# A fused attention and two-expert-layer kernel: small tables after the keys, divisions on GpSimd, a slot every six heads, and first weights fetched earlier

## The chip, the cores and the metric

The kernel runs on one core of one Trainium2 chip. The time is device microseconds for one execution, and the comparison is between the kernel before and the kernel after on the same inputs. TensorE is PE in the profile, VectorE is DVE, ScalarE is ACT, GpSimd is POOL and SyncE, which here only issues DMAs, is SP.

## The reference

```python
# attention: B=2, H=8, S=576, D=64
scores = matmul(q, k.T) / sqrt(D)
mask = scores >= 32nd largest score of the row
attn = softmax(where(mask, scores, -1e9)); attn /= sum + 1e-9
x = (attn @ v) as 1152 tokens x 512
# first expert layer: one expert of 8 per token
logits = x @ w_gate + modality_bias[modality_id]
e = argmax(logits);  gate = softmax(logits)[e]
x = gate * (relu(x @ w1[e]) @ w2[e])         # 512 -> 1024 -> 512
# second expert layer: all 4 experts on every token
p = domain_probs / (sum + 1e-9)
out = sum_e p[:, e] * (relu(x @ w1b[e]) @ w2b[e])
```

## The kernel before, in words

The 1152 tokens are nine tiles of 128 rows; a tile has eight heads, so attention is a list of 72 heads. All engines walk it in steps `p`, one head a step, each engine in its own fixed order. At step `p` PE computes half of a pair's scores (`scores`, L1433), then the product of attention and values of head `p-6` (`att_times_v`, L1445), then turns the attention rows of head `p-5` (`transpose_att`, L1413 and L1415), then what `beside()` gives it for that step. ACT copies the scores (L750), copies the turned rows of head `p-5` (`copy_attT`, L765 and L766) and the finished head `p-6` (`copy_av`, L773), then does its own share of `beside()`, and last the exponent of head `p-2` (L757, L759). DVE finds the 32nd largest score with four `max` and three `match_replace` a head, two heads at a time (`find_thresholds`, L1058, L1067, L1072). POOL applies the mask (`mask`, L637 and L640), except for the last two heads, which DVE masks itself (L1247). The attention rows of head `p-5` that PE turns must have been masked; a score ring of eight lets PE run ahead of DVE.

When all eight heads of a tile are there, DVE divides by the sum (`divide`: `first`, `second`, `third`, the last being L1096), SP stores the tile (`keep_x`), PE turns it (`x_transpose`, at the step that `x_at` names) and computes its routing logits (`x_logits`).

Tiles 0 to 2 are group a. Its tokens are sorted by expert into slots of 128 rows, and five slots (`SPREAD`) are worked through in plain fp32 beside the attention of the later tiles: eight up products of 512 columns (`a_up`, L1524), two sets of four transposes (`a_turn`), eight down products (`a_down`, L1540), and four transposes that turn the next slot's input (`a_x`). Each fp32 product is two rows in the trace. Step `A_START` = 43 begins slot 0 and every `A_STEP` = 7 steps a new one. In step `at+2` ACT applies the relu to the first half of the hidden values (`a_relu_half`, L801), in `at+3` to the second; PE turns the first half in `at+3` and the second in `at+4`; ACT copies the turned halves (`a_copy_hT`, L807) in `at+4` and `at+5`; PE does four down products in each of `at+5` and `at+6`; ACT copies the turned input of the next slot (`a_copy_xT`) in `at+6`. The fifth slot begins at step 71 and ends after the last head. A branch (`guarded`) covers inputs that need more than five slots; this input does not.

Tiles 3 to 8 are group b. Their slots follow the attention: DVE makes the tables (`pick`, `place`, with L1172 and L1176 in it), PE sums token numbers (`sum_tokens`), POOL gathers the rows of slot 0, PE turns them (`turn_slot`), ACT and DVE split them into high and low parts (L925, L1272), and each product is three fp32r ones (`product`, L1388 to L1390). Weights are split the same way: ACT writes the high part (`split_high`, L895), DVE the low one (`split_low`, L1267); POOL writes two of the low parts of the first expert's w1 (L679). SP fetches that w1 when slot 4 of group a has its up products, and its w2 after `a_d`, the store of slot 4 and the first gather. This input gives group b seven slots. Then the second layer runs densely over all tiles.

At the start the four small tables (`w_gate`, biases, modality, probabilities) are fetched from ACT's queue ahead of the keys' use: PE waits for all four before its first transpose and DVE works them up before the low parts of the keys (`key_low`, L1018).

Of the kernel before, what the change touches and what calls it, by code (L numbers as in the profile page):

```python
# [41 lines left out]
def attention_and_experts(nc, q, k, v, modality, w_gate, modality_bias, w1, w2, probs2, w1b, w2b, out, x_dram, y_dram):  # L42
# [24 lines left out]
    with ExitStack() as ctx:  # L67
# [150 lines left out]
        RANKS_AT, TOKENS_AT, A_START, A_STEP, SPREAD = 37, 40, 43, 7, 5  # L218
# [14 lines left out]
        FIRST_AT = HEADS  # L233
# [200 lines left out]
        def _(sp):  # L434
# [66 lines left out]

            def beside():
# [3 lines left out]
                for s in range(SPREAD):  # L506
# [6 lines left out]
                    if s + 1 < SPREAD:  # L513
                        a_load1(s + 1)
                yield from clock.until(1000)
                with sp.If(guarded(sp, GA, SPREAD)):
                    keep_x(T - 1)
                    a_store(SPREAD - 1)
# [12 lines left out]
                    first_up()  # L531
                with sp.Else():
                    sp.wait_ge(a_h, 2 * SPREAD)
                    first_up()
                    keep_x(T - 1)
                    a_store(SPREAD - 1)
                    for s in range(SPREAD, GA.slots):
                        sp.sem_inc(a_stored, 16)
# [5 lines left out]
            for t in range(T):  # L544
                if t == SPLIT:
                    sp.dma_start(k_raw[0:CUT, t], heads(k, 0, t * P, CUT)).then_inc(k_loaded[t], 16)
                    sp.dma_start(k_raw[CUT:P, t], heads(k, 1, 0, P - CUT)).then_inc(k_loaded[t], 16)
                else:
                    sp.dma_start(k_raw[:, t], heads(k, 0, t * P, P) if t < SPLIT else heads(k, 1, t * P - S, P)).then_inc(k_loaded[t], 16)
# [15 lines left out]
            sp.wait_ge(a_d, GA.slots)  # L565
            sp.wait_ge(slot_loaded[0], 16)
            ke = sp.value_load(GB.table_i[0:1, 1, E:E + 1], min_val=1, max_val=E)
            load(expert_of(0), 0, w2_raw, w2, w2_split, w2_loaded)
# [13 lines left out]
        def _(pool):  # L582
# [58 lines left out]

            def a_gather(s):
# [34 lines left out]
            for c in range(2):  # L677
                pool.wait_ge(w1_high, c + 1)
                nc.gpsimd.tensor_tensor(w1l[:, c, :], w1_raw[:, c, :], f32(w1h[:, c, :]), ALU.subtract).then_inc(w1_split, 1)  # L679
# [37 lines left out]
        def _(act):  # L717
            clock = Clock()
            act.dma_start(wg[:, :, :], w_gate.rearrange("(c p) e -> p c e", p=P)).then_inc(small_loaded, 16)
            act.dma_start(mbias[:, :, :], modality_bias.rearrange("(o m) e -> o m e", o=1).broadcast_to([P, 2, E])).then_inc(small_loaded, 16)  # L720
            act.dma_start(mod_i[:, :, :], modality.bitcast(I32).rearrange("(t p two) -> p t two", two=2, p=P)).then_inc(small_loaded, 16)
            act.dma_start(pr[:, :, :], probs2.rearrange("(t p) e -> p t e", p=P)).then_inc(small_loaded, 16)
# [92 lines left out]
            def beside():  # L815
# [186 lines left out]
        def _(dve):  # L1002
# [40 lines left out]
            for t in range(SPLIT + 1):  # L1043
                key_low(t)
# [758 lines left out]
```

## Time and profile before

| | |
|---|---|
| median of 3 runs | 932.89 us (931.22 to 933.59) |
| the profiled execution | 931.97 us, span 930.0 us |
| PE busy | 877.3 us (94%) |
| DVE busy | 561.2 us (60%) |
| ACT busy | 340.0 us (37%) |
| POOL busy | 285.4 us (31%) |
| granted TensorE clock, mean | 0.961 |

Times in the trace count from the start of the span. Attention takes about the first 400 us, group b's slots 421 to 520, the dense layer the rest. A PE row's busy time includes its pipeline, so merged rows overlap a little; differences of start times are used for prices.

### The profile page before, as it was taken

What the parts mean: (1) busy time and instruction counts of PE and PEld (TensorE: products, weight loads), DVE (VectorE), ACT (ScalarE), POOL (GpSimd) and SP (SyncE); (2) the same over time, 40 slices, a digit from 0 to 9 for tenths busy, and PEclk for the clock granted to TensorE, in tenths of its full rate; (3) what the DMA queues carried; (4) which work ended last, traced back from release to release, by engine and by line L of the source; (5) the groups of instructions that cost most, each with busy time, mean ns of one, the idle gap of its engine ahead of it and who ended that gap; (6) DMA issues with size and microseconds to landing.
All of it is one profiled execution on the core that took longest, in us unless ns stands there. A gap on an engine that the chain in (4) does not pass through costs nothing.

```text
span 930.0 us, 13557 instructions
## 1 busy us (share of the span) xinstructions
PE 877.3 (94%) x4883; PEld 729.4 (78%) x4883; DVE 561.2 (60%) x1103; ACT 340.0 (37%) x726; POOL 285.4 (31%) x231
## 2 busy tenths in 40 slices
PE   4899999995999999987999799999999999999998
PEld 3688888874666767745788689989998999889897
DVE  4999999999999999953292523414223422332121
ACT  3545555563656656423381412303121311222010
POOL 7676757655776667222110300000000000000000
PEclk8589999996999999978999999999999999999999
DMA  9130000005333632518174420022002200000001
GB/s 217 44 127 24 1 24 12 12 14 204 110 129 102 213 120 100 202 39 334 51 280 162 153 110 1 2 90 91 1 1 91 90 0 0 0 0 0 34 12 56
DMA packets 49394, 75.60 MB, mean 81 GB/s; under 512 B 24624, under 2 KB 24624, under 8 KB 49328
## 3 DMA queue, kind: packets, MB, share of 16 engines
q1 hardware_dynamic: 42160, 61.09, 19.0%
q0 software_dynamic: 4160, 13.63, 4.5%
q8 instruction: 35, 0.57, 0.3%
q10 hardware_dynamic: 3008, 0.05, 0.2%
q14 instruction: 31, 0.25, 0.1%
HBM read 63.49 MB, written 11.27 MB: 80 GB/s over the span
## 4 chain that ended last, share of the span: by engine, by line
PE 70%; POOL 13%; issue 11%; DMA 2%; DVE 2%; ACT 1%; SPq 0%; PEldq 0%; PEld 0%; POOLq 0%; DVEq 0%; ACTq 0%
PE bank L1388 17%; PE bank L1389 17%; PE bank L1390 17%; POOL att L637 7%; PE bank L1445 5%; PE bank L1524 4%; POOL att L640 3%; PE bank L1540 3%; PE bank L1383 3%; PE bank L1433 2%; PE bank L1415 2%; POOL v_one L598 1%; DMA w_raw<-in_moe_w_dram 1%; PE bank L1413 1%; POOL q_raw L591 1%
## 5 line engine op out<-in xcount | busy, mean ns | idle before, releaser
L637 POOL TENSOR_SCALAR att<-sc,top 128x576 f32<-128x576 f32 x70 | 120.8, 1726 | 115.2 <-DVE top L1072 115.0
L1072 DVE MAX8 top<-work 128x8 f32<-128x576 f32 x216 | 152.1, 743 | 0.1
L1388 PE MATMUL bank<-xT,w1h 128*128 128x384 f32 x384 | 129.3, 337 | 5.3 <-DVE w1l L1267 5.3
L1325 DVE SCALAR_TENSOR_TENSOR hT<-bank,hT 128x384 fp32r<-128x384 f32 x96 | 52.9, 557 | 130.5 <-ACT hT L969 130.1
L1389 PE MATMUL bank<-xT,w1l 128*128 128x384 f32 x384 | 128.9, 336 | 0.0
L1390 PE MATMUL bank<-xT,w1h 128*128 128x384 f32 x384 | 128.9, 336 | 0.0
L969 ACT ACTIVATE hT<-bank 128x384 fp32r<-128x384 f32 x96 | 46.9, 492 | 200.4 <-PE bank L1390 198.8
L1388 PE MATMUL bank<-w2h,hT 128*128 128x512 f32 x288 | 112.3, 390 | 1.2 <-DVE hT L1325 1.2
L1390 PE MATMUL bank<-w2l,hT 128*128 128x512 f32 x288 | 112.2, 390 | 0.0
L1389 PE MATMUL bank<-w2h,hT 128*128 128x512 f32 x288 | 112.2, 389 | 0.0
L1067 DVE MATCH_REPLACE8 work<-top,work 128x576 f32<-128x576 f32 x144 | 106.5, 745 | 0.0
L1445 PE MATMUL bank<-v_one,attT 128*128 128x65 f32 (+3 forms) x800 | 103.7, 280 | 0.8 <-ACT av L773 0.6
L1445 PEld LDWEIGHTS bank<-v_one,attT 128*128 128x128 f32 (+3 forms) x800 | 91.0, 188 | 15.9 <-issue 7.6
L640 POOL TENSOR_TENSOR att<-att,ex 128x576 f32<-128x576 f32 x70 | 99.0, 1414 | 5.8
L1337 DVE SCALAR_TENSOR_TENSOR x_tok<-bank,pr_e,x_tok 128x512 f32<-128x512 f32 x27 | 20.3, 750 | 115.0 <-PE bank L1390 115.0
L1388 PEld LDWEIGHTS bank<-xT,w1h 128*128 128x128 f32 x384 | 72.6, 189 | 6.0 <-DVE w1l L1267 5.7
L765 ACT ACTIVATE attT<-bank 128x512 f32<-128x512 f32 x72 | 43.0, 597 | 90.2 <-PE bank L1415 90.2
L1389 PEld LDWEIGHTS bank<-xT,w1l 128*128 128x128 f32 x384 | 72.5, 189 | 0.3
L1390 PEld LDWEIGHTS bank<-xT,w1h 128*128 128x128 f32 x384 | 72.5, 189 | 0.0
L1553 PE MATMUL bank<-v_one 128*128 128x260 f32 x286 | 71.8, 398 | 0.0
L750 ACT ACTIVATE sc<-bank 128x576 f32<-128x576 f32 x72 | 46.5, 646 | 60.2 <-PE bank L1433 59.9
L1388 PEld LDWEIGHTS bank<-w2h,hT 128*128 128x128 f32 x288 | 54.1, 188 | 12.5 <-DVE hT L1325 1.5
(266 smaller groups left out, 1415.1 us busy)
## 6 DMA issues: line engine op xcount, KB each, us to landing
w_raw<-in_moe_w_dram SPq DMA_DIRECT2D x96, 512.0 KB, 5.9
q_raw<-in_q_dram SPq DMA_DIRECT2D x18, 128.0 KB, 2.6
v_one<-in_v_dram POOLq DMA_DIRECT2D x18, 128.0 KB, 5.7
out_dram<-x_tok SPq DMA_DIRECT2D x9, 256.0 KB, 2.0
k_raw<-in_k_dram SPq DMA_DIRECT2D x8, 256.0 KB, 5.2
y_dram<-zero POOLq DMA_DIRECT2D x2, 1024.0 KB, 6.7
y_dram<-b_ys POOLq DMA_DIRECT2D x7, 256.0 KB, 2.6
x_dram<-x_cur SPq DMA_DIRECT2D x6, 256.0 KB, 6.6
```

What stands on the lines that cost most here:

```text
L637: nc.gpsimd.tensor_scalar(att[:, g % ATR, :], sc[:, g % RING, :], top8[:, g % RING, 3, 7:8], None, ALU.is_ge).then_inc(keep_made, 1)
L640: nc.gpsimd.tensor_tensor(att[:, g % ATR, :], att[:, g % ATR, :], ex[:, g % EXR, :], ALU.mult).then_inc(att_made, 1)
L750: nc.scalar.activation(sc[:, g % RING:g % RING + 2, cols], bank[:, SB:SB + 2, 0:HS], ACT.Copy, scale=float(D) ** -0.5).then_inc(sc_copied, 1)
L969: nc.scalar.activation(hTh(b)[:, f, :], bank[:, HB + f % 4, 0:BW], ACT.Relu).then_inc(h_high, 1)
L1067: nc.vector.match_replace(out=work[:, j, :], in_to_replace=top8[:, g % RING, i, :], in_values=sc[:, g % RING, :] if i == 0 else work[:, j, ...
L1072: nxt = nc.vector.max(out=top8[:, g % RING, i + 1, :], in_=work[:, j, :])
L1325: nc.vector.scalar_tensor_tensor(out=hTl(b)[:, f, :], in0=bank[:, HB + f % 4, 0:BW], scalar=0.0, in1=f32(hTh(b)[:, f, :]), op0=ALU.max, op ...
L1388: nc.tensor.matmul(dst, high_lhs, high_rhs, start=start, stop=False)
L1389: nc.tensor.matmul(dst, low_lhs, high_rhs, start=False, stop=False)
L1390: return nc.tensor.matmul(dst, high_lhs, low_rhs, start=False, stop=stop)
L1445: last = nc.tensor.matmul(bank[r0:r1, AVB, 0:W], attT[0:kk, g % 2, c, r0:r1], v_one[b][0:kk, h, c, :], start=(c == 0), stop=(c == KC - 1))
L1553: nc.tensor.matmul(bank[:, bk, 0:(KC - 1) * W], still[:, 0:P], moving, start=True, stop=True)
```

## The change

- Keys first: SP issues keys 0, 2 and 4, then the small tables, then keys 5 to 8; ACT issues keys 1 and 3. PE no longer waits for the small tables before its first transpose; DVE makes `key_low` of keys 0 to 4 before it works up the tables, and nine small products become one.
- `unread` puts products that nobody reads on PE: 14 before the keys, 8 before the first scores, 14 and 10 around `sum_tokens(GB)`.
- For tiles 0, 1, 3, 4, 5 and 6 the division's last product goes to POOL (`divided`), after the mask of the fifth head of the next tile. `second` on DVE then waits for the tile before.
- `A_STEP` is 6. ACT copies the next slot's turned input in step `at` instead of `at+6` of the slot before, and relu of half 1 and the copy of turned half 0 are both in `at+3`. PE turns half 0 in `at+2`, turns half 1 and does two down products in `at+3`, three in `at+4`, three in `at+5`.
- ACT splits the first expert's w1 at step 73; SP fetches w2 as soon as slot 4 has its down products and is stored. DVE's two w1 low parts lie between the two last divisions. In `place(GB)` token numbers are made before the slot table is finished.
- The first expert of group b is spread at step 66 instead of 72. In the last slot DVE splits w1 before it copies the slot's result.

```diff
-        RANKS_AT, TOKENS_AT, A_START, A_STEP, SPREAD = 37, 40, 43, 7, 5
+        RANKS_AT, TOKENS_AT, A_START, A_STEP, SPREAD = 37, 40, 43, 6, 5
-            return next((t for t in range(T - 1) if p == t * H + (19 if TB <= t < T - 2 else 17)), None)
+            return next((t for t in range(T - 1) if p == t * H + (18, 18, 17, 19, 19, 19, 19, 17)[t]), None)
-        FIRST_AT = HEADS
+        FIRST_AT = HEADS - 6
+        ON_POOL = (0, 1, 3, 4, 5, 6)
...
+            sp.dma_start(k_raw[:, 0], heads(k, 0, 0, P)).then_inc(k_loaded[0], 16)
+            sp.dma_start(k_raw[:, 2], heads(k, 0, 2 * P, P)).then_inc(k_loaded[2], 16)
...
+            def divided(t):
+                pool.wait_ge(norm_step, 2 * t + 2)
+                if t >= 1:
+                    pool.wait_ge(turn_made, turn_use["x", t - 1])
+                    pool.wait_ge(x_kept, t * 16)
+                nc.gpsimd.tensor_tensor(x_cur[:, :].rearrange("p (h d) -> p h d", d=D), av[:, t % 2, :, 0:D],
+                                        rden[:, :].rearrange("p (h o) -> p h o", o=1).broadcast_to([P, H, D]), ALU.mult).then_inc(x_ready, 1)
...
                 mask(g)
+                if g % H == 4 and g // H - 1 in ON_POOL:
+                    divided(g // H - 1)
...
# ACT, beside()
-                a_copy_xT(0)
                 for s in range(SPREAD):
                     at = A_START + A_STEP * s
+                    yield from clock.until(at - (s == 0))
+                    a_copy_xT(s)
                     if s >= 1:
-                        yield from clock.until(at)
                         a_copy_y(s - 1)
                     yield from clock.until(at + 2)
                     a_relu_half(s, 0)
                     yield from clock.until(at + 3)
                     a_relu_half(s, 1)
+                    a_copy_hT(s, 0)
                     yield from clock.until(at + 4)
-                    a_copy_hT(s, 0)
-                    yield from clock.until(at + 5)
                     a_copy_hT(s, 1)
-                    yield from clock.until(at + 6)
-                    if s + 1 < SPREAD:
-                        a_copy_xT(s + 1)
+                yield from clock.until(A_START + A_STEP * SPREAD)
+                a_copy_y(SPREAD - 1)
+                with act.If(guarded(act, GA, SPREAD)):
+                    act.sem_inc(passed, 1)
+                with act.Else():
+                    split_high(0, w1_raw, w1h, w1_loaded, w1_high)
...
# PE, beside()
                     a_up(s, up_parts[6:8])
+                    a_turn(s, 0)
                     yield from clock.until(at + 3)
-                    a_turn(s, 0)
+                    a_turn(s, 1)
+                    a_down(s, (0, 1))
                     yield from clock.until(at + 4)
-                    a_turn(s, 1)
+                    a_down(s, (2, 3, 4))
                     yield from clock.until(at + 5)
-                    a_down(s, (0, 1, 2, 3))
-                    yield from clock.until(at + 6)
                     if s + 1 < SPREAD:
                         a_x(s + 1)
-                    a_down(s, (4, 5, 6, 7))
+                    a_down(s, (5, 6, 7))
...
# PE, start and end of attention
+            def unread(bk, n):
+                for i in range(n):
+                    nc.tensor.matmul(bank[:, bk, 0:P], ident[:, :], ident[:, :], start=True, stop=True)
-            pe.wait_ge(small_loaded, 64)
+            unread(TXB, 14)
...
             more_ranks(GB, GB.tiles - 1, 3)
+            unread(AVB, 14)
             sum_tokens(GB)
+            unread(AVB, 10)
...
# DVE, before the tables and in the last slot
+            split_low(0, w2_raw, w2h, w2l, w2_high, w2_split, (0, 1, 2))
             slot_xT_low(0)
+            split_low(0, w2_raw, w2h, w2l, w2_high, w2_split, (3,))
...
+            def last_slot(s):
+                split_low(ke, w1_raw, w1h, w1l, w1_high, w1_split)
+                copy_y(s - 1)
```

## Rows read from the trace of the kernel before

**Rows 1.** Busy time by stretch: start, end, length, each engine, granted clock, DMA.
```profile
245.00:390.00 145.00, 144.58 (x845) 98.12 (x846) 143.82 (x309) 84.83 (x214) 93.71 (x62) 1.00 0.41 142
```
**Rows 2.** Timeline of the start: start, duration, engine, line, names, count, idle before.
```profile
7.89 3.65 PE L1383 MATMUL bank<-ident,k_raw 128*128 128x128 f32 x16 [7.89 <-DMA pr<-in_moe_domain_probs_dram]
...
16.80 0.61 PE L1433 MATMUL bank<-kTh,qTh 64*128 64x288 f32 x2 [3.00 <-DVE kTl L1018]
...
20.44 1.42 DVE L1058 MAX8 top<-sc 128x8 f32<-128x576 f32 x2 [3.74 <-ACT sc L750]
```
**Rows 3.** Timeline of DVE around one tile's division.
```profile
297.40 0.80 DVE L1096 TENSOR_TENSOR x_cur<-av,rden 128x512 f32<-128x512 f32 x1
298.12 1.41 DVE L1058 MAX8 top<-sc 128x8 f32<-128x576 f32 x2
```
**Rows 4.** Groups by line of POOL: count, busy, mean ns, idle before.
```profile
L591 POOL TENSOR_TENSOR q_raw<-q_raw,q_high 128x512 f32<-128x512 f32 x9 | 11.5, 1282 | 4.4 <-ACT q_high L726 4.4
```
**Rows 5.** Timeline of PE: starts of heads' scores.
```profile
229.81 0.40 PE L1433 MATMUL bank<-kTh,qTh 64*128 64x288 f32 x2
...
286.23 0.40 PE L1433 MATMUL bank<-kTh,qTh 64*128 64x288 f32 x2
...
289.38 0.40 PE L1433 MATMUL bank<-kTh,qTh 64*128 64x288 f32 x2
...
295.53 0.40 PE L1433 MATMUL bank<-kTh,qTh 64*128 64x288 f32 x2
...
302.06 0.40 PE L1433 MATMUL bank<-kTh,qTh 64*128 64x288 f32 x2
...
307.30 0.40 PE L1433 MATMUL bank<-kTh,qTh 64*128 64x288 f32 x2
...
372.77 0.40 PE L1433 MATMUL bank<-kTh,qTh 64*128 64x288 f32 x2
```
**Rows 6.** Timeline of ACT inside one such step.
```profile
285.90 0.60 ACT L765 ACTIVATE attT<-bank 128x512 f32<-128x512 f32 x1 [1.27 <-PE bank L1415]
...
286.66 0.59 ACT L801 ACTIVATE hs<-bank 128x512 f32<-128x512 f32 x1
```
**Rows 7.** Window of PE behind group b's first product; granted clock third from last.
```profile
422.00:424.00 2.00, 2.00 (x7) 0.55 0.94 350
```
**Rows 8.** Timeline from the last attention product to slot 0.
```profile
397.98 1.44 PE L1445 MATMUL bank<-v_one,attT 128*128 128x65 f32 x10
...
403.27 4.73 POOL L679 TENSOR_TENSOR w1l<-w_raw,w1h 128x1024 fp32r<-128x1024 f32 x2 [19.11 <-ACT w1h L895]
...
404.13 1.67 DVE L1172 TENSOR_TENSOR b_cmp_pre<-below,b_counts 128x144 f32<-128x144 f32 x1
...
406.17 1.87 DVE L1176 CAST b_table_i<-b_table 128x18 int32<-128x18 f32 x1
...
413.01 0.17 DVE L1215 CAST b_tok_i<-bank 128x14 int32<-128x14 f32 x1
...
420.85 0.49 PE L1388 MATMUL bank<-w1h,b_xsTh 128*128 128x512 f32 x1 [2.64 <-DVE b_xsTl L1272]
```
**Rows 9.** Timeline of PE and its weight loads in slots 0 to 2.
```profile
432.56 1.12 PE L1383 MATMUL bank<-ident,b_hs 128*128 128x128 f32 x4 [4.36 <-ACT b_hs L939]
...
440.77 0.19 PEld L1388 LDWEIGHTS bank<-w1h,b_xsTh 128*128 128x128 f32 x1
...
453.85 0.19 PEld L1388 LDWEIGHTS bank<-w1h,b_xsTh 128*128 128x128 f32 x1
```
**Rows 10.** Timeline from the last slot to the dense layer.
```profile
516.18 3.90 ACT L895 ACTIVATE w1h<-w_raw 128x1024 fp32r<-128x1024 f32 x4 [1.99 <-issue]
...
519.76 0.69 DVE L1286 COPY b_ys<-bank 128x512 f32<-128x512 f32 x1 [4.63 <-PE bank L1390]
520.37 4.62 DVE L1267 TENSOR_TENSOR w1l<-w_raw,w1h 128x1024 fp32r<-128x1024 f32 x4
...
525.04 0.69 PE L1388 MATMUL bank<-xT,w1h 128*128 128x384 f32 x1 [5.32 <-DVE w1l L1267]
```

More of the change, by code:

```diff
@@ L718, in _ @@
             clock = Clock()
[L719 to L722, printed above, removed]
+            for t in (1, 3):
+                act.dma_start(k_raw[:, t], k[0, :, t * P:t * P + P, :].rearrange("h p d -> p h d")).then_inc(k_loaded[t], 16)
             def round_q(t):
@@ L829, in beside, with split_high @@
                     a_relu_half(s, 1)
+                    a_copy_hT(s, 0)
                     yield from clock.until(at + 4)
-                    a_copy_hT(s, 0)
-                    yield from clock.until(at + 5)
                     a_copy_hT(s, 1)
-                    yield from clock.until(at + 6)
-                    if s + 1 < SPREAD:
-                        a_copy_xT(s + 1)
+                yield from clock.until(A_START + A_STEP * SPREAD)
+                a_copy_y(SPREAD - 1)
[3 more added lines that the diff above has]
+                    split_high(0, w1_raw, w1h, w1_loaded, w1_high)
+            def split_high(kth, raw, high, loaded, done, parts=range(DC)):
+                n = raw.shape[1] // DC
+                for c in parts:
+                    act.wait_ge(loaded[c], kth * 16 + 16)
+                    nc.scalar.activation(high[:, c * n:(c + 1) * n, :], raw[:, c * n:(c + 1) * n, :], ACT.Copy).then_inc(done, 1)
             def a_rare_slots():
@@ L862, in _ @@
             for p in range(STEPS):
-                clock.now = min(p, AV_END - 1)
+                clock.now = p
                 high, low = q_at(p)
@@ L889, in _ @@
                     act.wait_ge(zero_set, 1)
-            def split_high(kth, raw, high, loaded, done, parts=range(DC)):
-                n = raw.shape[1] // DC
-                for c in parts:
-                    act.wait_ge(loaded[c], kth * 16 + 16)
-                    nc.scalar.activation(high[:, c * n:(c + 1) * n, :], raw[:, c * n:(c + 1) * n, :], ACT.Copy).then_inc(done, 1)
             read_rest_of_x()
@@ L1026, in over_t @@
                 return ap2.rearrange("p (o e) -> p o e", o=1).broadcast_to([P, n, E])
+            for t in range(SPLIT + 1):
+                key_low(t)
             step = chain(prn_step)
@@ L1139, in turn_experts @@
                 nc.vector.tensor_copy(first_less[:, :], GB.lidx[:, 0:1]).then_inc(first_seen, 1)
-                yield from clock.until(HEADS - 1.6)
+                yield from clock.until(FIRST_AT - 1)
                 dve.wait_ge(turn_made, turn_use["first", 0])
@@ L1222, in place, with split_low @@
                 dve.wait_ge(g.table_made, 2)
+            def split_low(kth, raw, high, low, high_sem, done, parts=range(DC)):
+                n = raw.shape[1] // DC
+                for c in parts:
+                    dve.wait_ge(high_sem, kth * DC + (c + 1))
+                    nc.vector.tensor_tensor(low[:, c * n:(c + 1) * n, :], raw[:, c * n:(c + 1) * n, :],
+                                            f32(high[:, c * n:(c + 1) * n, :]), ALU.subtract).then_inc(done, 1)
             def beside():
@@ L1228, in beside @@
                 yield from place(GA, 1, clock.until(TOKENS_AT - 1.8))
-                yield from clock.until(HEADS - 4)
-                yield from pick(GB, 0, GB.tiles - 2, 1)
+                yield from clock.until(FIRST_AT - 3)
+                yield from pick(GB, 0, GB.tiles - 3, 1)
             work_beside = beside()
@@ L1251, in _ @@
                 pass
-            for _ in pick(GB, GB.tiles - 2, GB.tiles - 1, 2):
+            for _ in pick(GB, GB.tiles - 3, GB.tiles - 1, 2):
                 pass
@@ L1258, in _ @@
             pick_last(GB)
-            for _ in place(GB, 3):
+            for _ in place(GB, 4):
                 pass
-            def split_low(kth, raw, high, low, high_sem, done, parts=range(DC)):
-                n = raw.shape[1] // DC
-                for c in parts:
-                    dve.wait_ge(high_sem, kth * DC + (c + 1))
-                    nc.vector.tensor_tensor(low[:, c * n:(c + 1) * n, :], raw[:, c * n:(c + 1) * n, :],
-                                            f32(high[:, c * n:(c + 1) * n, :]), ALU.subtract).then_inc(done, 1)
             def slot_xT_low(s):
@@ L1660, in _ @@
             q_transposes(0, "ql")
+            unread(SB, 8)
             pe.wait_ge(k_high, SPLIT + 1)
@@ L1663, in _ @@
             for p in range(STEPS):
-                clock.now = min(p, AV_END - 2)
+                clock.now = p
                 high, low = q_at(p)
```

103 lines of the change are left out of this document (59 added, 44 removed).

## The prediction

> **What bounds the kernel now.** I read first the windows by stage, then the waits, then the timeline of each engine, and the chain of waits last. From 245 to 390 us both PE (144.58 of 145 us) and DVE (143.82) are busy without a gap, at a granted clock of 1.00 [rows 1]. Two engines at 100% don't say which one sets the pace; PE's steps do. From the scores of head 43 to those of head 71 the trace has 142.96 us [rows 5], and the step's parts add up to just that. A step with one set of turned hidden values takes 3.15 us (286.23 to 289.38), one with four down products 6.15, the same with the next slot's input turned 6.53, one with three up products 5.24 [rows 5]. PE's own attention work, the query turns and routing left out, I take as 2.61 us a step. Then an up or a down product costs 0.88 us (5.24 - 2.61 over three; 6.15 - 2.61 over four), a turn 0.54, an input 0.38, and a slot 8 x 0.88 + 8 x 0.88 + 2 x 0.54 + 0.38 = 15.5 us. 28 steps x 2.61 + 4 slots x 15.5 = 135 us; the rest, 8 us, is what tiles add (turned queries, turned x, logits). PE never waits there, so it is limited by work, and runs only some 3 to 7 us ahead of DVE. This is what the change touches: work given to an earlier step in this stretch is not free.
>
> Before this stretch DVE sets the pace. Behind it come a chain through all engines (398 to 421 us), a first slot that waits for weights (4.36 us, [rows 9]), and the wait of 5.32 us before the dense layer [rows 10].
>
> **Start.** PE waits 7.89 us for the probabilities, and its first scores wait 3.00 us for the low keys, which stand behind the table work on DVE; the first maximum comes at 20.44 [rows 2]. Keys first removes the 3.00 us, unless the tables, now between the low keys and the first maximum and fetched behind five keys, arrive late. Earlier keys may give another 1. No row has the tables' new arrival. Bounds: 1.0 us gained (tables late), 4.5 (both waits gone); I take 3.2, nearer to the removed wait. The 14 `unread` products lie under the wait for the keys.
>
> **Divisions.** One costs DVE 0.72 us (297.40 to 298.12, [rows 3]). Only tiles 0 and 1 come before PE's bound stretch: -1.4 us. On POOL the like operation takes 1.28 us [rows 4], and tile 3's lies ahead of the gather that PE's step 42 waits for: +1.3. The other three shorten an engine that will then be waiting for PE: 0. The masks queued behind a division are 1.3 us later, under PE's lag. Together with the start, the scores of head 43 are 3.3 us earlier, at 226.5.
>
> **Six steps a slot.** From head 43 to 71 PE now does four whole slots, the up products, both turns and two down products of the fifth: 9.8 us more than four slots; with the spread of the first expert 10.0. Its cover before was the end of attention.
>
> **New waits within a step.** ACT copies the turned attention rows before its share of `beside()`, and cannot begin until PE has turned them. In the trace that copy starts at 285.90 and the relu behind it at 286.66, ending at 287.25 [rows 6]: about 1.6 us after PE has gone on to the next work (285.70 in the same timeline). Before, PE never used a result of the same step's ACT share at once. Now it does twice a slot. In step `at` PE's up products need `a_copy_xT(s)`, issued behind `copy_attT`; PE reaches them straight after its transposes. In `at+3`, `a_turn(s, 1)` needs the relu issued in the same place. (`at+2` is covered by two up products, 1.75 us, `at+4` by two down products.) From step 43 to 70 that is four and five times: 9 x 1.6 = 14.4 us. PE is in order; its attention work of the next head, DVE's next pair and the masks all stand behind. Bounds: 0, if ACT's share were always done in time, and 9 x 2.2 with the second half's copy not hidden.
>
> **The clock.** After PE had waited 2.64 us [rows 8] the granted clock was 0.55 in the stretch from 422 us [rows 7], half the full rate or little more, and the next eight products began 0.43 us apart instead of 0.23 (same timeline), a loss of 1.7. Whether waits of 1.6 us do this, amid heavy work, no row shows. Bounds: none of nine, and all nine (15 us). I take three: 5.1.
>
> By the Trainium skill, TensorE: Matmul & The Clock Gate, section "HAM oscillation — how this bites in real kernels", it is long gaps of PE that bring the clock down, and gaps like these would not; by it this term is 0 and the sum 5.1 lower. The trace agrees in part: no clock loss stands beside the short waits inside the slots.
>
> Scores of head 71: 372.77 - 3.3 + 10.0 + 14.4 + 5.1 = 399.0, 26.2 us later.
>
> **From head 71 to slot 0.** Before: 420.85 - 372.77 = 48.1 us. After: PE has six down products, steps 71 to 74 of attention, one logits and the ranks, some 16 us. ACT at step 73 copies y (0.5 us), runs a guard (1.0) and splits four parts of w1 (3.90, [rows 10]) before the exponent of the last head and the next copy, so that PE's next product starts at 20.4 instead of 16. Then two steps of 3.15 and the ranks bring the last attention product to 27.5; before it was 25.2 (397.98, [rows 8]). So removing a slot's work from the tail gains nothing here: the tail is a chain. Behind it, the tables: `b_cmp_pre` took 1.67 us and `b_table_i` 1.87 while POOL ran its two low parts (403.27 for 4.73 us, [rows 8]); the same lines took about 0.3 for group a. POOL's parts now come earlier: -2.95 us. Token numbers come 0.8 earlier. Against it DVE now has a guard and three w2 low parts (1.16 each by [rows 10], 4.62 for four) before the input's low part: from tokens made to slot 0's first product 7.8 us before (413.01 to 420.85), about 9.5 now. Net for this part -2.1. Stretch: 27.5 + 22.9 - 2.1 = 48.3: +0.2.
>
> The Trainium skill, SBUF — State Buffer, section "Who interferes with whom", says that a DVE instruction with two SBUF inputs, or a cast in a 2-port mode, can block on a GpSimd instruction that reads SBUF, whole instructions long. The two slow rows agree. It speaks against divisions on POOL only if DVE's searches were of that kind; they keep 0.74 us beside masks. By it the sum is unchanged.
>
> **Slot 0.** 420.85 to 440.77 is 19.9 us; a slot is 13.1 (440.77 to 453.85, [rows 9]). With w2 there in time the 6.8 us go, but PE again waits about 4 us before it, and keeps the 1.7 us of half clock: -5.1.
>
> **Last slot.** The w1 low parts (4.62 us) stood behind the result's copy. They now start with ACT's high parts (516.18, 3.90 long), the last ends near 521.8, the copy at 522.5, and PE starts at about 522.7 instead of 525.04 [rows 10]: -2.3. The copy itself is later against the slot's end by 2 us, and the gathers behind it; these had some 20 us of cover.
>
> **The sum.** 26.2 + 0.2 - 5.1 - 2.3 = +19.0 us: a span of 949.0, 951 for that execution; the profiled execution (931.97, span 930.0) lies 0.9 under the median 932.89, so the median is 951.9.
>
> **Rivals.** A: *the waits are covered.* If ACT is early enough in `at` and `at+3`, 14.4 + 5.1 us go: 932.4, no change. For it: in this stretch ACT is busy only 84.83 of 145 us [rows 1]. Against: its order is fixed, and it idles just before that copy for PE (1.27 us, [rows 6]). Chance 0.12.
>
> B: *the tail pays (the other side).* If ACT's split at step 73 hides, and if the tail before was held by PE's work on slot 4 and not by the chain, then the last attention product follows head 71 by about 18 us rather than 27.5, on top of A: 932.4 - 9.5 = 923. It decides if the waits of A are less than 14 us in sum. For it: PE's rows are unbroken from 372.77 up to 393 us. Against: the step's chain of 3.15 us remains for the last heads. Chance 0.20.
>
> C: *the waits without the clock.* 951.9 - 5.1 = 946.8. It is part of the forecast, with a third of its chance (by the Trainium skill's page on TensorE, named above, it would be the case). D: *the clock falls at every one, or DVE's wait for the spread of the first expert (its step 65, PE's 66) adds to it.* +10 us and more: 962. Chance 0.08.
>
> **How the numbers follow.** Forecast, with C, 0.60 (its own range 943 to 958); A 0.12; B 0.20; D 0.08. A change under 0.3% (2.8 us) can't be told from none by this measurement. Faster: B and a quarter of A, 0.23. Same: 0.09. Slower: the rest, 0.68. The range runs from 925, which leaves out most of B, to 960, which leaves out D.
>
> **What would show it.** In the profile after: PE waits for ACT xT and ACT relu in group a's slots, 1.6 us each, nine of them; DVE with idle time of 20 us and more before its first maximum of a pair, waiting for ACT's score copies; scores of head 71 at 390 to 400 us; `b_cmp_pre` and `b_table_i` at 0.3 us; no wait for w2 in slot 0; the dense layer's first product 2 us after the last slot's. It is wrong if DVE is without idle time until its last head, or if the last attention product follows the last scores by under 20 us.

## The result

| | before | after |
|---|---|---|
| median of the runs | 933.24 us (931.22 to 934.76, 4 runs) | 955.85 us (951.39 to 958.36, 4 runs) |
| ratio, 95% interval | | 1.0238 (1.0194 to 1.0283) |
| span of the profiled execution | 930.0 us | 952.6 us |
| granted TensorE clock, mean | 0.961 | 0.953 |

The change makes the kernel 2.4% slower. The forecast was 951.9 us. Ratios here and below leave out executions more than 1.5% above the fastest of the same kernel: two of the ten of run 11, none elsewhere. The same milestones in both traces (starts, us), with what was forecast for each difference:

| | before | after | difference | forecast |
|---|---|---|---|---|
| scores of head 43 | 229.81 | 223.94 | -5.9 | -3.3 |
| head 43 to head 71 | 142.96 | 171.89 | +28.9 | +29.5 |
| head 71 to slot 0's first product | 48.08 | 53.51 | +5.4 | +0.2 |
| slot 0 | 19.9 | 14.8 | -5.1 | -5.1 |
| last slot's first w1 high part to the dense layer | 8.86 | 6.88 | -2.0 | -2.3 |

The dense layer itself takes 406.2 us (405.0 before), slots 1 to 6 the same time to within 0.4 us, and the sum is the +22.6 us of the spans. That the total came out 3.6 us from the forecast (+22.6 for +19.0) owes something to luck: head 43 came 2.6 us earlier than forecast and slot 0 5.2 us later behind head 71, and these two errors, the largest of the table, partly cancel.

### The profile page after: what moved, and what is told of

Read it like the earlier page. It is cut to its first block, busy times and chain, and to the rows that moved or that the text cites. A ratio compares the mean times of both kernels' runs of the same rounds, so it can differ in the third digit from the quotient of the medians.

```text
span 952.6 us, 13783 instructions
## 1 busy us (share of the span) xinstructions
PE 893.9 (94%) x4983; PEld 744.9 (78%) x4983; DVE 552.4 (58%) x1089; ACT 339.2 (36%) x726; POOL 291.0 (31%) x237
## 4 chain that ended last, share of the span: by engine, by line
PE 71%; POOL 13%; issue 11%; ACT 2%; DVE 1%; DMA 1%; DVEq 0%; POOLq 0%; ACTq 0%; SPq 0%
PE bank L1426 17%; PE bank L1427 16%; PE bank L1428 16%; POOL att L653 7%; PE bank L1483 5%; PE bank L1564 4%; PE bank L1580 4%; POOL att L656 3%; PE bank L1421 3%; PE bank L1471 2%; PE bank L1453 2%; POOL v_one L614 1%; PE bank L1451 1%; POOL q_raw L607 1%; PE bank L1697 1%
```

## The profile after

Windows of all engines, head 43 to head 71 and from there to slot 0: after, then the same two stretches before. Columns: window, length, busy time and count of PE, PEld, DVE, ACT, POOL, granted clock, DMA share, GB/s.

```profile
223.94:395.83 171.89, 159.64 (x898) 102.06 (x898) 147.13 (x314) 87.60 (x214) 101.89 (x69) 0.96 0.38 129
395.83:449.34 53.51, 43.83 (x235) 37.96 (x235) 30.24 (x81) 19.43 (x42) 17.32 (x11) 0.72 0.27 93
```

```profile
229.81:372.77 142.96, 142.88 (x867) 95.80 (x866) 142.79 (x305) 84.96 (x210) 100.13 (x67) 0.99 0.37 126
372.77:420.85 48.08, 41.12 (x209) 27.92 (x209) 35.46 (x93) 17.65 (x42) 13.58 (x9) 0.89 0.35 122
```

PE was busy for the whole first stretch before (as in [rows 1]). Now it is idle for 12.25 us of it, DVE for 24.8 us, and in the second stretch the mean clock is 0.72 where it was 0.89. PE's waits in the first stretch, after: total, times, longest.

```profile
PE bank L1421 <- ACT hs L827: 6.5, 5, 1.4
PE bank L1564 <- ACT xsT L821: 5.7, 4, 1.4
```

Five and four, 12.2 us, eight of 1.44 us and one of 0.76: all that PE waits for there. One step of each kind on the timeline:

```profile
245.20 0.21 ACT L799 ACTIVATE av<-bank 128x65 f32<-128x65 f32 x1
245.30 0.59 ACT L827 ACTIVATE hs<-bank 128x512 f32<-128x512 f32 x1
245.78 0.60 ACT L833 ACTIVATE hsT<-bank 128x512 f32<-128x512 f32 x1
245.95 0.66 PE L1421 MATMUL bank<-ident,hs 128*128 128x128 f32 x4 [1.44 <-ACT hs L827]
...
262.02 0.60 ACT L791 ACTIVATE attT<-bank 128x512 f32<-128x512 f32 x1 [1.41 <-PE bank L1453]
...
262.67 0.21 ACT L799 ACTIVATE av<-bank 128x65 f32<-128x65 f32 x1
262.78 0.59 ACT L821 ACTIVATE xsT<-bank 128x512 f32<-128x512 f32 x1
263.42 2.84 PE L1564 MATMUL bank<-w_raw,xsT 128*128 128x512 f32 x6 [1.44 <-ACT xsT L821]
```

ACT's share of the slot stands behind the copies of `attT` and `av`, which it can't begin before PE has turned the attention rows; PE's next instruction needs that share. DVE's waits, same stretch, show who pays behind PE; before, it had none there:

```profile
DVE top L1077 <- ACT sc L776: 18.4, 9, 4.1
DVE first_less L1165 <- PE bank L1505: 3.4, 1, 3.4
DVE top L1077 <- POOL att L656: 2.7, 1, 2.7
```

Windows of PE, 10 us each: busy, granted clock, DMA share, GB/s. The first three are the only ones under 0.98 between 230 and 400 us; the last three lie in the drain.

```profile
300.00:310.00 10.00, 10.00 (x44) 0.85 0.53 195
...
350.00:360.00 10.00, 8.56 (x47) 0.83 0.69 236
...
370.00:380.00 10.00, 8.56 (x40) 0.83 0.72 233
...
410.00:420.00 10.00, 8.46 (x47) 0.61 0.68 236
420.00:430.00 10.00, 10.00 (x47) 0.50 0.01 2
430.00:440.00 10.00, 8.65 (x42) 0.52 0.08 29
```

The drain itself, answering to [rows 8]:

```profile
409.15 3.89 ACT L871 ACTIVATE w1h<-w_raw 128x1024 fp32r<-128x1024 f32 x4
410.28 4.68 POOL L707 TENSOR_TENSOR w1l<-w_raw,w1h 128x1024 fp32r<-128x1024 f32 x2 [7.80 <-ACT w1h L871]
...
414.05 1.53 DVE L1284 SCALAR_TENSOR_TENSOR att<-sc,top,ex 128x576 f32<-128x576 f32 x1 [6.16 <-ACT ex L785]
...
414.84 2.56 PE L1483 MATMUL bank<-v_one,attT 128*128 128x65 f32 x10 [0.50 <-ACT av L799]
...
419.65 2.56 PE L1483 MATMUL bank<-v_one,attT 128*128 128x65 f32 x10 [1.04 <-ACT av L799]
...
426.72 2.42 PE L1483 MATMUL bank<-v_one,attT 128*128 128x65 f32 x10
...
433.20 0.60 PE L1539 MATMUL bank<-b_onehot,before 128*128 128x8 f32 x2 [0.98 <-DVE b_onehot L1181]
434.07 5.96 PE L1697 MATMUL bank<-ident 128*128 128x128 f32 x28
...
434.81 0.31 DVE L1195 TENSOR_TENSOR b_cmp_pre<-below,b_counts 128x144 f32<-128x144 f32 x1
...
435.49 0.17 DVE L1199 CAST b_table_i<-b_table 128x18 int32<-128x18 f32 x1
...
440.71 0.17 DVE L1213 CAST b_tok_i<-bank 128x14 int32<-128x14 f32 x1 [1.38 <-PE bank L1547]
...
448.51 0.68 DVE L1306 TENSOR_TENSOR b_xsTl<-bank,b_xsTh 128x512 fp32r<-128x512 f32 x1
...
449.34 0.79 PE L1426 MATMUL bank<-w1h,b_xsTh 128*128 128x512 f32 x1 [3.22 <-DVE b_xsTl L1306]
```

Ten attention products, 1.44 us in [rows 8], take 2.4 to 2.6 us here, at a clock of 0.50, and the last heads follow each other in 4.81 and 7.07 us. The kernel before ran its last heads and their routing at full clock (PE, window in us, length, busy, clock, DMA share, GB/s):

```profile
388.00:401.00 13.00, 12.03 (x96) 1.00 0.45 163
```

The start, answering to [rows 2]:

```profile
6.91 1.91 PE L1421 MATMUL bank<-ident,k_raw 128*128 128x128 f32 x16
...
12.59 0.40 PE L1471 MATMUL bank<-kTh,qTh 64*128 64x288 f32 x2
...
15.46 1.42 DVE L1077 MAX8 top<-sc 128x8 f32<-128x576 f32 x2 [1.21 <-ACT sc L776]
```

And the last slot's end, answering to [rows 10]:

```profile
539.50 3.90 ACT L871 ACTIVATE w1h<-w_raw 128x1024 fp32r<-128x1024 f32 x4 [1.95 <-issue]
...
545.14 0.68 DVE L1320 COPY b_ys<-bank 128x512 f32<-128x512 f32 x1
...
546.38 0.66 PE L1426 MATMUL bank<-xT,w1h 128*128 128x384 f32 x1 [3.29 <-DVE b_ys L1320]
```

## The experiments

Times are medians with lowest and highest; the ratio is against runs of the kernel before on the same chip (933.3 to 935.0 us). The last two columns are read from each kernel's profiled execution. "To 71" is from the scores of head 43 to those of head 71, "drain" from there to slot 0's first product, in brackets the drain up to the last attention product.

| | us | ratio (95%) | to 71 | drain |
|---|---|---|---|---|
| before, profiled | | | 142.96 | 48.1 (25.2) |
| after | 955.85 | 1.0238 | 171.89 | 53.5 (30.9) |
| 1 turns covered, early xT copy | 938.65 (936.96 to 939.96) | 1.0052 (1.0034 to 1.0070) | 150.95 | 57.4 (35.1) |
| 2 before, late xT copy | 940.63 (939.20 to 943.75) | 1.0076 (1.0047 to 1.0105) | 148.80 | 49.8 (26.9) |
| 3 before, new start | 929.53 (925.28 to 933.31) | 0.9967 (0.9949 to 0.9985) | 142.87 | 47.4 (25.2) |
| 4 after, seven steps | 929.96 (925.08 to 936.86) | 0.9958 (0.9926 to 0.9989) | 143.22 | 56.3 (28.6) |
| 5 after, early xT copy | 942.80 (942.53 to 947.14) | 1.0077 (1.0050 to 1.0105) | 161.95 | 53.4 (31.6) |
| 6 as 1, split spread out | 938.88 (933.36 to 940.42) | 1.0035 (1.0016 to 1.0055) | 149.53 | 60.1 (35.5) |
| 7 before, three parts | 931.61 (928.23 to 932.29) | 0.9954 (0.9934 to 0.9974) | 142.85 | 58.8 (25.2) |
| 8 before, divisions | 933.28 (928.31 to 934.90) | 0.9972 (0.9954 to 0.9991) | 142.99 | 48.1 (25.2) |
| 9 as 1, twelve products more | 940.10 (935.19 to 942.06) | 1.0069 (1.0048 to 1.0090) | 150.98 | 60.0 (38.3) |
| 10 before, start, divisions, last slot | 927.84 (924.83 to 928.86) | 0.9929 (0.9913 to 0.9946) | 143.78 | 48.0 (25.2) |
| 11 as 1, four products more | 936.06 (927.23 to 943.57) | 1.0012 (0.9981 to 1.0043) | 151.04 | 54.8 (34.8) |
| 12 as 10, nothing held back | 925.93 (924.86 to 929.09) | 0.9923 (0.9895 to 0.9951) | 142.66 | 53.8 (28.4) |

**1. The waits covered.** The changed kernel, still in six steps, with the work ordered so that no product needs ACT's share of its own step:

```diff
# ScalarE: the next slot's rows at the end of the slot before
+                    yield from clock.until(at + 5)
+                    if s + 1 < SPREAD:
+                        a_copy_xT(s + 1)
# TensorE
-                    yield from clock.until(at + 3)
+                    yield from clock.until(at + 4)
                     a_turn(s, 1)
-                    a_down(s, (0, 1))
-                    yield from clock.until(at + 4)
-                    a_down(s, (2, 3, 4))
+                    a_down(s, (0, 1, 2, 3))
                     yield from clock.until(at + 5)
                     if s + 1 < SPREAD:
                         a_x(s + 1)
-                    a_down(s, (5, 6, 7))
+                    a_down(s, (4, 5, 6, 7))
```

> Six steps a slot as in the kernel after, but no result of ACT's share is used in the step in which it is made: the next slot's turned input is copied in at+5, under four down products; half 1 is turned in at+4 and followed by four down products, and the last four are in at+5. Theory (the nine waits cost themselves and three falls of the clock): no PE wait for the relu or the input copy, heads 43 to 71 take 171.9 - 12.2 - 5.1 = about 155 us, the granted clock there is 1.00, and the time is 955.9 - 17 = about 938 us, some 2 less if the fifth slot's work goes behind head 71. Rival (the packing itself is the cost, the waits only show where it surfaces): other waits take their place, heads 43 to 71 stay near 170 us, time 950 or more.

938.65: 17.2 us of the loss were the nine waits and what came with them. From 43 to 71 the stretch loses 20.9 us and PE's waits for hs and xsT are gone. The drain got longer, by 3.9 us: eight down products and one turn stand behind head 71 here instead of six down products, and the clock is at 0.50 for some 30 us of it.

**2. One kind of wait alone.** The kernel before, with `a_copy_xT(s)` moved from the end of slot s-1 into step `at`, ahead of `a_copy_y(s - 1)`.

> The kernel before with one thing moved: ACT copies the next slot's turned input in step at, straight behind its copy of the turned attention rows, instead of in at+6 of the slot before. Theory: four waits of PE of 1.4 us each in front of the first up product of slots 1 to 4, none of them hidden since PE sets the pace, three or four before head 71: +5.8 us, and +1.7 for each fall of the clock: 939 to 941 us. Rival (PE's lead over DVE covers them): 933 us, no change.

7.0 us slower than the 933.6 of its comparison, in a kernel that is otherwise untouched, for four waits of 1.44 us, 5.7 in all. Against the kernel before, the scores of heads 44 to 50 come 1.1 us later, those of 51 to 57 2.8, of 58 to 64 4.5, of 65 to 71 6.2; the fourth wait lies behind head 71 and the drain is 1.7 us longer. So each wait costs 1.70 us, a little more than its idle time, and the four make up 6.8 of the 7.0. The clock fell behind none of them: it is at 1.00 in every 10 us window from 240 to 400 us. The same four waits taken out of the changed kernel are experiment 5.

**3. The start alone.** The kernel before, with the new order of the loads, `key_low` ahead of the tables and the unread products.

> The kernel before with the change's start alone: keys first, tables behind them, one product for nine, 14 and 8 unread products. Theory: the first maximum at about 15.5 us instead of 20.4, kept through DVE's stretch and PE's, so 933.2 - 5 = 928 us. Rival (given back at the first masks, which wait for POOL's constants and value loads, or at step 42, which waits for a gather): 931 to 933 us.

929.53, 4.1 us under the median of its comparison, with an interval of 1.4 to 4.8 us of gain. Its profiled execution (925.28, span 923.5 us) is the fastest of its ten. The order of the loads and the unread products were not tested apart.

**4. Everything but the six steps.** The changed kernel with `A_STEP = 7` and the slot's old order, and with DVE's w1 low parts behind the tables.

> The kernel after with group a's slots in seven steps again, in the order of the kernel before on all engines; ACT's split of w1 and DVE's two low parts then fall behind the end of attention as before. Start, divisions on POOL, tables without POOL beside them, early w2 and the last slot's order stay. Theory: heads 43 to 71 take 143 us again; of the kernel before's 933.2 us go 5.9 (head 43), 2.0 (last slot) and something between 0 and 8 (tables, w2 in slot 0): 918 to 925 us. Rival (the divisions on POOL or the tail cost as much as the six steps do): 935 us or more.

The six steps, with the order that goes with them, are what costs 26 us. But the tail gave nothing: slot 0 starts 56.3 us behind head 71 where it was 48.1, and that eats what start and slot 0 bring. Of the 8.2 us, 3.4 come before the last attention product, 2.4 from there to the token numbers, and 2.4 from these to slot 0's first product. Slot 4's down products now stand among the last heads and behind them, and `b_xsTl`, whose input is there at 420.8 us, starts only at 424.10, behind three w2 low parts. In this order ACT's split and POOL's low parts lie beside the tables again (`b_cmp_pre` 1.79 us, `b_table_i` 1.87), so the run does not test the forecast's -2.95 us for tables without them.

**5. Four of nine waits.**

```diff
                     a_copy_hT(s, 1)
+                    yield from clock.until(at + 5)
+                    if s + 1 < SPREAD:
+                        a_copy_xT(s + 1)
```

> The changed kernel with one thing undone: ScalarE copies the next slot's rows (xT) at the end of the step in which TensorE made them, as before the change, so that the next slot's first product does not wait for that copy. My reading: the four waits for xsT (5.7 us of 12.2) go, the five for hs (6.5 us) stay, and one or two of the three clock falls go with them: scores head 43 to 71 from 171.9 to about 165 us, run 948 (945 to 951). Rival, that the wait only hides work that is then late elsewhere (the copy pushes the next group's ScalarE work back): head 43 to 71 above 169 us, run 953 to 956.

942.8, below my range. The waits behaved (only the five for hs are left, 6.5 us), one window under 0.98 is left of three (310 to 320 us, 0.83), and the stretch is 9.9 us shorter: 5.7 of waits, some 3.3 of clock. So a wait of 1.4 us costs about 2.5 here (9.9 over four), the falls of the clock included, and 1.7 in run 2, where the clock stayed up. The profiled execution (947.14) is the slowest of the five, so the medians, 13.1 us apart, moved further than this trace.

**6. The block in the drain.** As 1, with ACT's four w1 high parts in steps 74 to 77, one in each, and no block of 3.9 us.

> As the run with covered turns and an early xT copy (938.65 us), and ScalarE's four parts of the first weights' split in four steps behind one another, not in one block of 3.9 us ahead of the last heads' exponents. Reading 1, the block made the last heads late, left TensorE idle, and so brought its clock down from about 395 us on: clock at full level until the last attention product, head 71 to slot 0 from 57.4 to about 51 us, run 931 to 934. Reading 2, the clock falls there because the slot work is over by step 73 and only light products are left: the tail stays at half clock, head 71 to slot 0 at 56 to 58 us, run 937 to 940.

Reading 2: 35.5 us to the last attention product (35.1 without the spreading), the clock at 0.50 from 390 to 410 us. The whole drain is 60.1 us, 2 longer than that reading had it.

**7. Early w2 in the kernel before.** Start, last slot, and w2 loaded when slot 4's down products are done (`sp.wait_ge(a_d, SPREAD); first_down()` behind `a_store`), ACT's copy of it ahead of `slot_xT(0)`.

> The kernel before with three parts of the change: keys first and tables behind them (alone 929.5 us), the first w2 of the second group loaded when the last spread slot's down products are done and its high parts copied ahead of the slot's rows, and the last slot's w1 low parts ahead of the copy of its output. Seven-step slots, all divisions on VectorE. By the sums: slot 0 takes 14.8 us where it took 19.9 (-5.1), the handover to the dense part -2.1: run 922.3 (920 to 925). Rival, the earlier load takes DMA from the keeping of the last rows and the gather, so the slot starts later by as much: 926 to 929.

Neither reading. 931.61, and the timeline tells why:

```profile
412.75 0.60 ACT L820 ACTIVATE ys<-bank 128x512 f32<-128x512 f32 x1 [9.49 <-PE bank L1550]
413.38 0.33 SPq L482 DMA_DIRECT2D y_a<-ys  x1
414.46 7.76 SPq L489 DMA_DIRECT2D w_raw<-in_moe_w_dram  x8
...
425.42 0.58 ACT L932 ACTIVATE b_xsTh<-bank 128x512 fp32r<-128x512 f32 x1
...
426.86 0.79 PE L1396 MATMUL bank<-w1h,b_xsTh 128*128 128x512 f32 x1 [11.50 <-DVE b_xsTl L1277]
```

Slot 4's last products end only at 412.7, so nothing can be loaded early, and ACT, now waiting for w2 first, copies the slot's rows 10 us late. That points to these two rows of the kernel before:

```profile
403.40 6.24 PE L1540 MATMUL bank<-w_raw,hsT 128*128 128x512 f32 x8
411.26 0.83 PE L1507 MATMUL bank<-b_slot_token,b_row_hot 128*128 128x14 f32 x6 [1.62 <-DVE b_row_hot L1198]
411.95 5.38 PE L1540 MATMUL bank<-w_raw,hsT 128*128 128x512 f32 x8
```

The eight down products of slot 4 were held back on purpose (`clock.now = min(p, AV_END - 2)`) and ran while DVE made the tables and the gather was under way. They cost the kernel before little. The six-step order puts them between heads 43 and 73, where PE's work sets the pace.

**8. The divisions alone.** `ON_POOL`, `divided`, the wait in `second`, and the new `x_at`, in the kernel before.

> The kernel before with only the divisions part: six of the nine divisions' products on GpSimd, and the rows' turning placed to suit. By my sum -1.4 +1.3, so 933 (within 1 us of the kernel before), scores head 43 to 71 between 142 and 144 us. Rival, VectorE bounds the steps with a division in them, so each of the six gives back up to its 0.7 us: 929. Rival on the other side, GpSimd's product delays the mask product that the exponents wait for: 936 or more.

933.28 against 934.96, -1.7 with an interval of 0.8 to 4.3 us of gain; head 43 comes 0.9 us earlier and the stretch to 71 is the same. There is no sign of the +1.3. The time lies between my reading and the first rival (929).

**9. Is it the clock?** As 1, and in the steps 74 to 77:

```diff
+                if p >= HEADS + 2:
+                    for i in range(3):
+                        nc.tensor.matmul(bank[:, 1, :].rearrange("p (o c) -> p o c", o=4), ident[:, :],
+                                         ident[:, :].rearrange("p (o c) -> p o c", o=1).broadcast_to([P, 4, P]), start=True, stop=True)
```

> As the run with covered turns and an early xT copy (938.65 us, clock at half from 392 to 425 us), and three products of 128x512 whose result nobody reads (0.45 us each at full clock, 12 in all, 5.4 us) at the end of each of the steps 74 to 77, in which TensorE has no slot's work left. Reading 1, the clock falls in the tail because only light products are left there: with the added ones it stays full until the last attention product, which then comes about 27 to 29 us behind head 71 and not 35, and the run takes 932 to 935. Reading 2, the tail is set by the chain from the exponents over VectorE and ScalarE to TensorE, whatever TensorE's clock: the added products come on top, 940 to 944.

The clock is that of reading 1, the time (940.10) that of reading 2. Windows of PE in this run, then in run 1:

```profile
392.00:401.00 9.00, 9.00 (x31) 0.50 0.65 233
401.00:418.00 17.00, 16.63 (x88) 1.00 0.05 17
```

```profile
392.00:401.00 9.00, 9.00 (x42) 0.50 0.64 233
401.00:415.00 14.00, 12.43 (x55) 0.50 0.06 20
```

The clock came back behind the first three products, and the attention products fell from 2.56 us to 1.36. But the twelve took 13.1 us, and the chain beside them gave less than that back. So the half clock is real, other work on PE ends it, and filling by three a step is too dear: the last attention product comes 3.2 us later than in run 1.

**10. A candidate.** Start, divisions and the last slot's order, tail and slots as before: the terms that stood by themselves.

> The candidate from the parts that were worth something by themselves: keys first and tables behind them (-4.1 us alone), the six divisions on GpSimd (-1.7 alone), and the last slot's w1 low parts ahead of the copy of its output (a handover of 11.1 us where it was 13.1). Seven-step slots and the tail of the kernel before. If the parts add up: 933.5 -4.1 -1.7 -2.0 = 926 (924 to 928). Rival, the divisions' gain is the scatter of the measurement: 928 to 930.

927.84, within the range: 5.5 us of the 7.8 that the parts promise. Slot 0 takes 22.1 us in its profiled execution, and 17.3 in run 3's; ACT copies the last of w2's high parts 10.8 us behind slot 0's first product there and 8.0 us in run 3, each waiting for the load.

**11. One product for three.** As 9 with `range(1)`.

> As the run with three unread products of 128x512 in each of the steps 74 to 77 (940.1 us; they took 13.0 us and TensorE's clock was full from 401 on), with one in each. If the clock comes back with one as it did with three, the four cost some 3 us and give back the light steps' half clock as before: 934 to 936. Rival, one is too little to bring it back: the tail stays at half clock as in the run without them and pays them at 0.9 us each, 940 to 943.

936.06, at the edge of the first reading, though the runs lie 16 us apart and the interval includes no difference from the kernel before. The clock is at 0.62, 0.70 and 0.83 in the three windows from 390 to 420 us; it comes back at about 406 us, where it came back at 401 in run 9.

**12. Early w2, done so that it can work.** As 10, and:

```diff
 # TensorE
-                clock.now = min(p, AV_END - 2)
+                clock.now = p
-            clock.now = AV_END - 1
-            advance(work_beside)
+            unread(AVB, 14)
             sum_tokens(GB)
+            unread(AVB, 10)
 # SyncE, once the last spread slot is through
+                    sp.wait_ge(a_d, SPREAD)
+                    first_down()
                     keep_x(T - 1)
 # ScalarE
+            split_high(0, w2_raw, w2h, w2_loaded, w2_high)
             slot_xT(0)
-            split_high(0, w2_raw, w2h, w2_loaded, w2_high)
```

> The candidate (927.84 us: keys first, divisions on GpSimd, last slot's order; seven-step slots), and its last slot's eight down products no longer held back for the time in which the tables are made (in the kernel before they run at 403.40 and 411.95, 6.24 and 5.38 us, ahead of the second group's first rows), but in steps 76 and 77; unread products in their place as in the changed kernel; and so w2 of the second group's first expert loaded some 15 us earlier, slot 0 in 15 us and not 20. By my reading the moved products cost 3.6 to 4 us on the path to the tables, and slot 0 gives 5 to 7 back: 925 to 926. Rival, as in the run with seven-step slots and the changed tail, what the earlier load gives back is less than what the products cost once they are out of the tables' shadow: 928 to 931.

925.93, the fastest median of all, 2 us under run 10. The last attention product comes 3.2 us later behind head 71 than in run 10 (28.4), slot 0 starts 5.3 us later, and it takes 14.8 us where it took 22.1. The trade is near even, and the intervals of 10 and 12 overlap: 12 beats both kernels (0.9923), whether it beats 10 stays open.

## Why the prediction was right

**The nine waits: right.** Nine forecast, nine found, on the two instructions named, 12.2 us where 14.4 stood (1.36 each, not 1.6). Run 2 makes four such waits by themselves and run 5 takes four away.

**The clock: right in size.** Three falls were forecast at 1.7 each; three windows show 0.83 to 0.85, 1.6 us each. Each fall begins right behind a wait, and with fewer waits there are fewer windows under full clock: three of nine waits here, one of five in run 5, none without waits in run 1. But run 2's four waits of the same length brought no fall, so that the forecast took just three of nine was luck: no row gave that count. By the Trainium skill, TensorE: Matmul & The Clock Gate, section "HAM oscillation — how this bites in real kernels", gaps like these would bring no fall; fourteen of these eighteen agree with it and four do not.

**The moved work: 10.0 forecast, 8.0 measured** (150.95 in run 1, a wait of 0.9 in it, against 142.96). Work, waits and clock make 25 of the 28.9 us. Of the other 3.9, run 2 explains some 2.3: there a wait of 1.44 us costs 1.70, and nine such differences are 2.3. No row gives a name to the last 1.6 us; measured in the same way run 5 has as much. The stretch as a whole, 28.9 for 29.5, is closer than its terms: the work was taken 2 us and the waits 2.2 us too dear, and what I had no term for came to about the same.

**Head 71 to slot 0: the step that failed.** I wrote that removing a slot's work from the tail "gains nothing here: the tail is a chain", with steps of 3.15 us for the last heads, and +0.2 in all. It lost 5.4. From the product behind ACT's split to the last attention product I had 7.1 us, two steps of 3.15 and the ranks; the trace has 4.81 and 7.07, 11.9 us, at a clock of 0.50 from 412.6 us on. So the last attention product came 30.9 us behind head 71, not 27.5. The block of ACT's split, which I had charged with 4.4 us, is not the cause: PE waits 0.50 us behind it, and run 6, which spreads it in the order of run 1, gains nothing. Run 9 shows that with products of 128x512 in these steps the clock is full again.

What brought the clock down there stays open. That slot work is over is not enough: in the kernel before, the last 128x512 product of these steps ends at 387.2 us, and the clock held until 401.9 us, 14.7 us on; in the kernel after it ends at 405.6 us and the clock fell 7 us later. An idle gap differs too. Ahead of one of the last heads PE idles 0.61 us in the kernel before and in run 4, where the clock held, and 1.04 us (at 408 us in the kernel after) in all six-step kernels, where it fell 0.5 to 3.7 us behind the gap. No run changes this gap alone.

The other 1.8 us of the 5.2: behind the last attention product the last tile's routing still runs at 0.50, 6.5 us up to the product at 433.20 where the kernel before takes 4.5. The tables are as cheap as forecast (0.31 and 0.17 us), but the first unread products end at 440 us while DVE is through with `b_row_hot` at 438.8 us, so that the token sum starts 0.9 us late. From the token numbers to slot 0 it is 8.6 us, 0.9 less than forecast, although three w2 low parts hold `b_xsTl` until 448.51, 1.7 us behind its input.

I had also given the moved products a cover that they did not have: "Its cover before was the end of attention". It was the tables and the gather behind attention, in which PE has nothing else to do.

**The two slow rows.** `b_cmp_pre` at 1.67 us before and 0.31 now, without POOL's low part beside it; in exchange `att` takes 1.53 us at 414.05, beside POOL's w1l, and 0.82 in the head before. Run 4, with POOL's low parts beside the tables again, has 1.79 us for `b_cmp_pre`. This agrees with the Trainium skill, SBUF — State Buffer, section "Who interferes with whom".

**Start: under-sized.** -5.0 at the first maximum where -3.2 was taken, beyond even the bound of 4.5. The tables came in time, both waits went, and the keys' transposes start at 6.91 and not 7.89. The sum had no term for their pace: the sixteen take 1.91 us where they took 3.65 [rows 2], behind 14 unread products that I had only as lying under a wait. Alone the start is worth 4.1 us of 933.6 (run 3).

**Divisions: the +1.3 us was wrong.** Alone they give 1.7 us (0.8 to 4.3) where the forecast was 0.1, -1.4 and +1.3; the price for tile 3 does not show (run 8).

**Slot 0, last slot: right.** 14.8 us for slot 0 and -2.0 for the last slot. But slot 0's 5 us are no free gain: they need w2's buffer early, and that needs slot 4's last products out of the tables' shadow (runs 7, 4 and 12).

**The rivals.** A and B needed the waits to be covered: they were not. With them covered by hand (run 1) the time is 938.65, above both 932.4 and 923, because the drain is 9 us longer, at half clock, and the last attention product comes 35.1 us behind head 71, not B's 18. C is the forecast without its clock, and the clock was there. D's wait for the first expert appears on DVE (3.4 us) without PE waiting.

## What to carry to other kernels

- A wait of 1.4 us between two engines in a fully packed stretch costs its whole length and some more: 1.7 us here with the clock at full level (run 2), 2.5 where falls of the clock came with it (run 5). Before a schedule is shortened by a step, check for each product whether its input is made in the same step by an engine that stands behind this one.
- Work held back for a stretch in which its engine would idle cost little here. Packing it earlier gives a tidier schedule and costs its full price, 8 us here, and another part of the same change (the early w2 load) may depend on it: price the two together.
- Test parts by themselves. Here the start is worth 4.1 us, the divisions 1.7 and the last slot's order 2.0 by the trace; the total time with the six steps shows none of them.

## What the runs showed of the hardware

- TensorE's clock stood at 0.50, the 1.2 GHz level, for 12.43 busy of 14 us in the drain of run 1, with attention, routing and turning products in it, none wider than 128 columns. Six instructions of 128x512 later it was at 1.00 in run 9 and stayed there for 17 us, with the same small products and more of the wide ones between them. Wide products are not the only thing that came before a return: in run 1 it was back at about 421 us, and in the kernel after at about 439.5, each while 28 unread products of 128x128 ran back to back. And the kernel before ran small products of the same kinds at 1.00 from 388 to 401 us, 12.03 us busy of 13.
- Three idle gaps of 1.44 us out of nine gaps, eight of them that long and one of 0.76 (before the instructions at 299.20, 354.38 and 373.83 us) had a stretch of half clock right behind them, six had none. In run 5 it was one of five, in run 2 none of four. What sets the four apart no run here tells. Windows of PE after the first of them, one microsecond each:

```profile
299.00:300.00 1.00, 0.80 (x2) 0.79 1.01 387
300.00:301.00 1.00, 1.00 (x3) 0.50 0.99 381
...
302.00:303.00 1.00, 1.00 (x2) 0.51 0.83 287
303.00:304.00 1.00, 1.00 (x6) 1.00 1.03 389
```

  The clock is at its lower level for some 3.3 us while PE is busy, here with products of 128x512, and full again after that. Work at half pace for 3.3 us is the 1.6 us that each fall costs, an estimate from these windows.
